# A second feed-forward layer with one level of Strassen's algorithm, in chunks of 768 tokens

### What does this kernel compute?

```python
def reference(**kwargs):
    ...
    attn_out = _attn_ref(**attn_kwargs)
    B, H, S, D = attn_out.shape                       # 4, 8, 576, 64
    x = np.ascontiguousarray(attn_out.transpose(0, 2, 1, 3)).reshape(B * S, H * D)
    x = _moe_ref(x=x, **moe_kwargs)                   # 2304 tokens, 512 -> 768 -> 512
    return _moe2_ref(x=x, **moe2_kwargs)

def _moe2_ref(x, w_in, w_out) -> np.ndarray:          # 2304 tokens, 512 -> 2048 -> 512
    h = x @ w_in
    g = np.maximum(0.01 * h, h)
    return (g @ w_out).astype(np.float32)
```

### What was edited?

The first layer of the second feed-forward is computed with one level of Strassen's algorithm (in Winograd's form): a block of 512x256 weights and one of 512x768 tokens are cut in halves along each axis, and seven products of sums of the blocks stand for the eight products of the blocks. A chunk now has 768 tokens, in two halves of 384. A "quad" is 256 hidden columns for one chunk: seven products of 6 matmuls (2 blocks of the contraction by 3 passes), each of 384 columns, that gather in two PSUM banks. Some of the four results come as the sum of two banks: ScalarE copies one to SBUF and VectorE adds the other. There are 3 chunks of 8 quads. GpSimd forms the sums of the token blocks and of the weight blocks; the sums of the weights, high and low parts, take 14 tiles of 128x256 for each quad, too much for SBUF in all, so they are made in the first chunk, stored to DRAM and read back in the two others. The outputs of a quad (6 blocks of 128 tokens by 2 hidden tiles by 3 passes, of 512 columns) stand between the products of the next quad. The loops over chunks, which were loops of the chip, are now written out. The diff is cut to its core; names of semaphores and buffers that only follow are left out.

```diff
-CH = 384
-NCH = TOK // CH
-NTT = CH // P
-FW = KM * P + DM
 W1W = KM * 3 * P
 NW = 2 * NF1
-EARLY = 6
+EARLY = 4
...
+    put(NM * 4 + 2, ("LX", 0))
+    put(NM * 4 + 3, ("LU", 0))
+    put(NM * 4 + 5, ("B", 0))
+    for n in range(EARLY):
+        put(NM * 4 + 6 + 2 * n, ("X2", 0, n))
+    put(NM * 5 + 4, ("U", 0))
+    put(NM * 5 + 5, ("LU", 1))
+    put(NM * 5 + HG + 1, ("U", 1), *(("LO", f) for f in range(4)))
+    put(NG - 1, ("O", 0), ("O", 1))
...
+CH = 768
+HALF = CH // 2
+NCH = TOK // CH
+NTT = CH // P
+NP = 7
+NQ = NF2 // 2
+NQT = NCH * NQ
+U_DMAS = (16, 32)
+X2_POOL = (1, 3, 5)
+X2_BLOCK = (0, 5, 1, 2, 3, 4, 5)
+TILES = (3, 4, 5, 0, 1, 2)
+PARTS = ((0, 0), (1, 1), (0, 1), (1, 0))
...
+            def load_tokens(c):
+                if c == 0:
                     sp.wait_ge(att_done, JOBS)
                     sp.wait_ge(combined, COMBINED[NU])
-                if f == EARLY:
+                    for i in range(2):
+                        sp.wait_ge(y_stored[i], 16 * KM * 3 // 2 + CREDIT)
+                else:
+                    sp.wait_ge(x2_lo_dve, x2_low(c - 1, NP - 1)[1])
+                    sp.wait_ge(x2_lo_pool, x2_low(c - 1, X2_POOL[-1])[1])
+                    if c > 1:
+                        sp.wait_ge(out_stored, 16 * NTT * (c - 1) + CREDIT)
...
+            def load_quad(q):
+                if q:
+                    sp.wait_ge(u_split, q)
+                sp.dma_start(u_raw.rearrange("p k f e -> p k (f e)"),
+                             v_in[:, 2 * q * P:2 * (q + 1) * P].rearrange("(k p) n -> p k n", p=P)).then_inc(u_loaded, 16)
+            def store_quad(q):
+                sp.wait_ge(u_split, q + 1)
+                for place, kept in u_places(q):
+                    sp.dma_start(kept, place).then_inc(u_stored[q % 2], 16)
+            def reload_quad(quad):
+                sp.wait_ge(l1_done, NP * (quad - 1))
+                if quad == NQ:
+                    for i in range(2):
+                        sp.wait_ge(u_stored[i], U_DMAS[i] * NQ // 2)
+                for place, kept in u_places(quad):
+                    sp.dma_start(place, kept).then_inc(u_reloaded[quad % 2], 16)
+            def load_second(f):
+                if f == 0:
                     sp.wait_ge(mlp_done, NM * (NC1 - 1) + HG)
+                sp.dma_start(o_raw[:, f], v_out[f * P:(f + 1) * P, :]).then_inc(o_loaded[f], 16)
...
+            for f in range(4, NF2):
+                load_second(f)
...
+            for quad in range(NQT):
+                c, q = divmod(quad, NQ)
+                if c == 0:
+                    store_quad(q)
+                    if q + 2 < NQ:
+                        load_quad(q + 2)
+                if quad + 1 >= NQ and quad + 1 < NQT:
+                    reload_quad(quad + 1)
+                if c and q == 0:
+                    store_outputs(c - 1)
+                if q == 1 and c + 1 < NCH:
+                    load_tokens(c + 1)
...
+            def quad_sums(q):
+                a = u_raw.rearrange("p (j k) i e -> p i j k e", j=2)
+                pool.wait_ge(u_loaded, 16 * (q + 1))
+                if q:
+                    pool.wait_ge(u_hi_ready, 3 * q)
+                else:
+                    pool.wait_ge(x_split, sum(SPLITS))
+                nc.gpsimd.tensor_tensor(u_sums[:, 1], a[:, 1, 0], a[:, 1, 1], ALU.add).then_inc(s_ready, 1)
+                nc.gpsimd.tensor_tensor(u_sums[:, 2], a[:, 0, 0], a[:, 1, 0], ALU.subtract).then_inc(s_ready, 1)
+                pool.wait_ge(s_ready, 4 * q + 1)
+                nc.gpsimd.tensor_tensor(u_sums[:, 0], u_sums[:, 1], a[:, 0, 0], ALU.subtract).then_inc(s_ready, 1)
+                pool.wait_ge(s_ready, 4 * q + 3)
+                nc.gpsimd.tensor_tensor(u_sums[:, 3], a[:, 0, 1], u_sums[:, 0], ALU.subtract).then_inc(s_ready, 1)
+            def quad_low(q):
+                for i, (hi, lo, raw) in enumerate(u_pieces(q)):
+                    pool.wait_ge(u_hi_ready, 3 * q + i + 1)
+                    last = nc.gpsimd.tensor_tensor(lo, raw, hi.bitcast(F32), ALU.subtract)
+                last.then_inc(u_split, 1)
...
+                if c == 0 and 1 <= q < NQ - 1:
+                    quad_sums(q + 1)
+                    quad_low(q + 1)
+                if c == 0 and q:
+                    second_low(2 * q)
+                    second_low(2 * q + 1)
+                if q == 0:
+                    tokens_low(c, 5)
+                if q == 3 and c + 1 < NCH:
+                    token_sums(c + 1)
+                if q == NQ - 1 and c + 1 < NCH:
+                    tokens_low(c + 1, 1)
+                    last_sum(c + 1)
+                    tokens_low(c + 1, 3)
...
+            def product(quad, n):
+                c, q = divmod(quad, NQ)
+                if n == 0:
+                    if c == 0:
+                        pe.wait_ge(u_split, q + 1)
+                    else:
+                        pe.wait_ge(u_reloaded[quad % 2], U_DMAS[quad % 2] * ((quad - NQ) // 2 + 1))
+                if q == 0:
+                    by_pool, count = x2_low(c, n)
+                    pe.wait_ge(x2_lo_pool if by_pool else x2_lo_dve, count)
+                if n == 0:
+                    if quad:
+                        pe.wait_ge(added, 3 * quad)
+                    else:
+                        wait_evacuated(("M", NG - 4))
+                elif n == 1:
+                    if quad:
+                        pe.wait_ge(g_raw_ready, 4 * quad)
+                    else:
+                        wait_evacuated(("M", NG - 3))
+                elif n == 3:
+                    pe.wait_ge(added, 3 * quad + 1)
+                elif n == 6:
+                    pe.wait_ge(added, 3 * quad + 2)
                 else:
+                    pe.wait_ge(copied, 3 * quad + {2: 1, 4: 2, 5: 3}[n])
+                whi, wlo = u_part(quad, n)
+                xhi, xlo = x2_part(n)
+                ps = l1_bank(quad, n in (1, 3, 5))
+                first = n in (0, 1, 3)
+                for k in range(KT):
+                    nc.tensor.matmul(ps, wlo[:, k], xhi[:, k], start=(first and k == 0), stop=False, skip_group_check=True)
+                    nc.tensor.matmul(ps, whi[:, k], xlo[:, k], start=False, stop=False, skip_group_check=True)
+                    last = nc.tensor.matmul(ps, whi[:, k], xhi[:, k], start=False, stop=(k == KT - 1), skip_group_check=True)
+                last.then_inc(l1_done, 1)
+            def outputs(quad, k):
+                c, q = divmod(quad, NQ)
+                tt = TILES[k]
+                half, t = divmod(tt, NTT // 2)
+                if k in (0, NTT // 2):
+                    pe.wait_ge(g_split, 4 * quad + (3 if k == 0 else 4))
+                if k == 0 and c == 0:
+                    pe.wait_ge(o_split, 2 * q + 2)
+                if q == 0 and c:
+                    pe.wait_ge(out_evac_dve if k % 2 else out_evac_act, NTT // 2 * (c - 1) + k // 2 + 1 + CREDIT)
+                ps = l2_bank(tt)
+                for i in range(2):
+                    f = 2 * q + i
+                    ghi, glo = (g_tile(buf, quad, PARTS.index((i, half)))[:, t * P:(t + 1) * P] for buf in (h_hi, h_lo))
+                    nc.tensor.matmul(ps, glo, o_hi[:, f], start=(f == 0), stop=False)
+                    nc.tensor.matmul(ps, ghi, o_lo[:, f], start=False, stop=False)
+                    last = nc.tensor.matmul(ps, ghi, o_hi[:, f], start=False, stop=(f == NF2 - 1))
+                last.then_inc(l2_done, 1)
             pe.wait_ge(combined, COMBINED[NU])
+            for quad in range(NQT):
+                for n in range(NP):
+                    product(quad, n)
+                    if quad == 1 and n == 0:
+                        for g in (NG - 2, NG - 1):
+                            wait_evacuated(("M", g))
+                    if quad and n < NTT:
+                        outputs(quad - 1, n)
+            for k in range(NTT):
+                outputs(NQT - 1, k)
...
+            def copy(quad, i):
+                act.wait_ge(l1_done, NP * quad + (1, 3, 4)[i])
+                if quad:
+                    act.wait_ge(added, 3 * (quad - 1) + (1, 3, 2)[i])
+                nc.scalar.activation(p_copy[i], l1_bank(quad, i == 2), ACT.Copy).then_inc(copied, 1)
+            def leaked(quad):
+                act.wait_ge(l1_done, NP * (quad + 1))
+                if quad:
+                    act.wait_ge(g_raw_ready, 4 * quad)
+                else:
+                    for i in range(2):
+                        act.wait_ge(y_stored[i], 16 * KM * NC1 // 2 + CREDIT)
+                nc.scalar.activation(leak, l1_bank(quad, 0), ACT.Copy, scale=0.01).then_inc(leak_done, 1)
...
+            for quad in range(NQT):
+                c, q = divmod(quad, NQ)
+                after, before = q == 0, q == NQ - 1 and c + 1 < NCH
+                copy(quad, 0)
+                if quad:
+                    g_high(quad - 1, 3)
+                if before:
+                    tokens_high(c + 1, 0)
```

(203 more changed lines are left out.)

196 lines of the change are left out of this document (87 added, 109 removed).

### What does the profiler show before the change?

How to read it: one execution, slowest core, us unless ns; L and a number is a source line. 1 busy time by engine, 2 the same in 40 slices (tenths; PEclk the granted TensorE clock), 3 DMA queues, 4 the chain that set the end, 5 groups by cost and what they waited for, 6 DMA issues and landing times.

```text
span 819.8 us, 13782 instructions
## 1 busy us (share of the span) xinstructions
PE 800.4 (98%) x5614; PEld 731.6 (89%) x5614; DVE 334.7 (41%) x635; ACT 265.2 (32%) x644; POOL 113.5 (14%) x120
## 2 busy tenths in 40 slices
PE   8979899999999999999999999999999999999997
PEld 7868898998999999999999999999989999999996
DVE  6667577666555212212232232232233223223221
ACT  4355434433323121233254232232223223223222
POOL 4576211110010000015045100000000000000000
PEclk9889999999999999999999999999999999999999
DMA  8542332322121032020090020010002002001001
GB/s 288 179 146 70 108 112 95 119 70 81 57 68 35 1 106 93 9 74 1 22 298 20 1 77 0 0 58 18 0 0 77 0 0 77 0 0 38 0 0 38
DMA packets 28268, 49.90 MB, mean 61 GB/s; under 512 B 2241, under 2 KB 17089, under 8 KB 28225
## 3 DMA queue, kind: packets, MB, share of 16 engines
q1 hardware_dynamic: 28224, 49.29, 18.5%
HBM read 39.85 MB, written 9.44 MB: 60 GB/s over the span
## 4 chain that ended last, share of the span: by engine, by line
PE 93%; DVE 4%; issue 1%; ACT 1%; ACTq 0%; DVEq 0%
PE mlp_ps L705 21%; PE mlp_ps L707 20%; PE mlp_ps L706 20%; PE att_ps L784 8%; PE att_ps L786 8%; PE att_ps L785 8%; PE att_ps L694 1%; PE att_ps L607 1%; PE att_ps L655 1%; ACT prob_g L811 1%; PE att_ps L646 1%; PE att_ps L671 1%; PE att_ps L631 1%; DVE row_max L988 1%; PE mlp_ps L736 1%
## 5 line engine op out<-in xcount | busy, mean ns | idle before, releaser
L705 PE MATMUL mlp_ps<-x_hi,wa_lo 128*128 128x432 f32 (+2 forms) x648 | 223.5, 345 | 0.3 <-DVE x_lo L1053 0.3
L707 PE MATMUL mlp_ps<-x_hi,wa_hi 128*128 128x432 f32 (+2 forms) x648 | 219.3, 338 | 0.0
L706 PE MATMUL mlp_ps<-x_lo,wa_hi 128*128 128x432 f32 (+2 forms) x648 | 219.1, 338 | 0.0
L1114 DVE TENSOR_TENSOR h_raw<-mlp_ps,half_max 128x384 f32<-128x384 f32 x96 | 53.6, 558 | 215.5 <-ACT half_max L926 215.5
L705 PEld LDWEIGHTS mlp_ps<-x_hi,wa_lo 128*128 128x128 f32 x648 | 122.8, 190 | 8.7 <-issue 2.7
L706 PEld LDWEIGHTS mlp_ps<-x_lo,wa_hi 128*128 128x128 f32 x648 | 122.8, 190 | 4.5
L707 PEld LDWEIGHTS mlp_ps<-x_hi,wa_hi 128*128 128x128 f32 x648 | 122.7, 189 | 2.2
L926 ACT ACTIVATE half_max<-mlp_ps 128x384 f32<-128x384 f32 x96 | 47.2, 492 | 201.0 <-PE mlp_ps L707 201.0
L1118 DVE TENSOR_TENSOR h_lo<-h_raw,h_hi 128x384 fp32r<-128x384 f32 x96 | 55.6, 579 | 56.8 <-ACT h_hi L921 56.8
L921 ACT ACTIVATE h_hi<-h_raw 128x384 fp32r<-128x384 f32 x96 | 50.4, 525 | 60.0 <-DVE h_raw L1114 60.0
L784 PE MATMUL att_ps<-wa_hi,h_lo 128*128 128x512 f32 x162 | 64.2, 396 | 0.0
(11 more groups left out here) (117 smaller groups left out, 1144.6 us busy)
## 6 DMA issues: line engine op xcount, KB each, us to landing
kq_in<-in_kq SPq DMA_DIRECT2D x14, 576.0 KB, 3.9
v_rows<-in_v_sum SPq DMA_DIRECT2D x16, 288.0 KB
wa_raw<-in_w SPq DMA_DIRECT2D x6, 768.0 KB, 5.6
v_win<-in_v_band SPq DMA_DIRECT2D x12, 384.0 KB, 3.5
x_raw<-y_scratch SPq DMA_DIRECT2D x6, 768.0 KB, 4.7
out<-x_raw SPq DMA_DIRECT2D x18, 256.0 KB, 2.1
y_scratch<-y_out SPq DMA_DIRECT2D x16, 216.0 KB, 2.0
wa_raw<-in_w_in SPq DMA_DIRECT2D x9, 256.0 KB, 4.4
```

Source lines behind the costliest of these rows:

```text
L705: nc.tensor.matmul(ps, wlo, xhi, start=(n == 0), stop=False)
L706: nc.tensor.matmul(ps, whi, xlo, start=False, stop=False)
L707: last = nc.tensor.matmul(ps, whi, xhi, start=False, stop=(n == len(pairs) - 1))
L1114: nc.vector.tensor_tensor(h_raw[:, f % 2, 0:CH], mlp_ps[f % 4][:, 0:CH], half_max[:, f % 2, 0:CH], ALU.max).then_inc(g_raw_ready, 1)
```

### How long did it take before?

| | us |
|---|---|
| time, median of 3 runs | 822.92 (821.44 to 823.11) |
| profiled execution, its time | 821.55 |
| profiled execution, its span | 819.8 |
| TensorE matmuls busy | 800.4 (98%), 5614 instructions |
| VectorE busy | 334.7 (41%) |
| ScalarE busy | 265.2 (32%) |
| GpSimd busy | 113.5 (14%) |
| DMA | 49.90 MB, 61 GB/s in the mean; 298 GB/s in the busiest fortieth of the span (20.5 us) |

### What was expected?

TensorE was taken to set the pace from about 415 us on, by matmul count times spacing: 822.9 - 25.1 for removed matmuls + 3.8 + 3 + 1 for waits, late loads, chunk changes and tail = 805.6, so 805 us; range 799 to 814.

### Did it help?

Run time went down by 0.9%.

The changed kernel takes 814.38 us (median of 4 runs, 813.55 to 816.67) against 822.41 us of the kernel before (4 runs): a ratio of 0.991, 95% interval 0.988 to 0.993. It is faster by 8 us, 1%, where 18 were forecast, and 0.4 us above the upper edge of the range. The profiled execution has a span of 811.8 us, 8.0 less than before.

What follows compares the result with a forecast made beforehand.

Steps and rivals of the forecast that it cites:

- the price of what stands beside the matmuls: Added time in the second feed-forward: 3.8 us of waits in quad 0, 3 us in quads 1 and 2, 1 us for chunk changes and tail.
- 144 matmuls fewer are worth 25.1 us, all on the path: First layer: 1152 matmuls of 384 columns become 1008; at 0.1745 us each, 25.1 us saved, all on the path.
- In quad 0 nothing fills the gaps between the products: 3.8 us: Quad 0: no outputs between products, and copies, token splits 4 to 6 and adds stand in line; 3.8 us of waits.
- The weights of the third quad come late: 3 us: Quads 1 and 2: remaining w_out loads and a 1.8 MB store go ahead of quad 2's weights; 3 us allowed.
- The reloads of 1.8 MB for each quad hide: Weight reloads: 1.8 MB in 15.7 us need 117 GB/s, below the 298 GB/s of the busiest stretch, and should hide.
- Beside a quad VectorE has eleven operations near 0.56 us, which fit: VectorE beside each quad: eleven operations near 0.56 us, 6.2 us in all, fit in the quad's 15.7 us.
- chunk changes and the tail cost 1 us: Changes from chunk to chunk and the kernel's tail: together 1 us added.
- The way in which the forecast said it might end slower: Waits of 0.2 us in 168 products and GpSimd's first-chunk chain 1 us a quad add 42 us, near 840; slower 0.05.

### Why was the prediction wrong?

The forecast was 805 us with a range of 799 to 814; the changed kernel took 814.4 us, 8 us under the kernel before where 18 were forecast. The direction and the gain at the root of it were right; the price of what stands beside the matmuls was not: 7.8 us were forecast for it, and 18.6 us of stops came.

- *144 matmuls fewer are worth 25.1 us, all on the path.* Right. The trace has 5614 matmuls before and 5470 after, steady work goes at the same spacing (498 matmuls in 100 us without idle time), and a version rid of nearly all stops took 797.3 us, 25 us less than the kernel before.
- *In quad 0 nothing fills the gaps between the products: 3.8 us.* Right in kind and size: 3.3 us. The order of its copies and splits was the cause: with another order these waits fell to 0.7 us and the kernel went from 799.6 to 797.3 us.
- *The weights of the third quad come late: 3 us.* Right in kind, too small: 4.7 us. The weights took 12.5 us to land behind 3 MB of the other matrix and a store. With those loads put behind them the two stops went and the kernel took 811.2 us. Another 0.8 us is lost just before, at the outputs of quad 0; the forecast had no term for it, and the moved loads left it as it was.
- *The reloads of 1.8 MB for each quad hide.* Right: in the last chunk, with all of its reloads, no stop of TensorE is over 0.2 us.
- *Beside a quad VectorE has eleven operations near 0.56 us, which fit; chunk changes and the tail cost 1 us.* This is the step that failed. It took the operations of VectorE at the length that they have when GpSimd is idle, as it was in the kernel before from 480 us on, and compared sums of work with the length of a quad. The kernel before had the warning in its trace: its split, 559 ns in the median, took up to 1546 ns near 420 us, where GpSimd worked. VectorE's splits, and its leaky maximum of three of the four results, have two sources in SBUF, and such an operation is held while a GpSimd operation reads SBUF: up to 2.2 us instead of 0.56. The outputs of a quad wait for the last of a chain of these. In three quads GpSimd runs through token blocks of 128x768 at about 2.1 us each just then, and the outputs came 2.2 to 3.0 us late each time: 8.2 us, and 1.6 us more in matmuls at half the clock behind one of these stops. The forecast had 1 us, for chunk changes and the tail together; the tail became 1.2 us shorter.

**The main cause of the measured outcome**: GpSimd's reads of SBUF hold VectorE's two-source operations just ahead of the outputs. Of the 25.1 us that the removed matmuls gave, 18.6 us were lost again in stops, and 8.2 us of these are this cause's, 9.8 us with the stretch at half the clock behind one of them. It is shown from three sides. Three added subtractions on GpSimd in each of six quads of the last chunk, put at that moment, brought six stops of 2.2 us and 833.9 us; memsets there, which write and do not read, brought none and 813.5 us; the same subtractions 8 us earlier in the quad brought none in that chunk and 815.8 us. With GpSimd's token work of the later chunks left out (and their results so not computed) the kernel took 805.3 us, 9.1 us less. With all of it kept, the loads of the weights put first and GpSimd's operations put where VectorE has time, it took 799.6 us, against 811.2 us with the loads alone. That a stretch at half the clock belongs to this cause is not shown: with the token work left out, one came behind a stop of the late weights.

The Trainium skill, SBUF — State Buffer, section "Who interferes with whom", says that a VectorE instruction with two SBUF inputs contends with a GpSimd instruction that reads SBUF, not with one that only writes it. With that rule the traces agree: VectorE's split took 1816 ns in the median beside subtractions, 554 ns beside memsets.

The way in which the forecast said it might end slower, a small wait at every product and a GpSimd chain too long for its quad, did not come: between the products of the last chunk there is no wait, and GpSimd's chain was late for a quad only behind the late weights.

### What carries over to other kernels?

When work is given to GpSimd beside VectorE, do not ask only whether the sums fit: list VectorE's operations with two SBUF sources, find those on the chain that the matmuls wait for, and keep GpSimd's reads away from them. Here, moving GpSimd operations within the chunk removed all three stops; cutting them into thirds made the stops shorter, but GpSimd then waited in its turn and was late elsewhere. And a load that starts a serial chain goes ahead of bulk that is needed later.

### What did the runs show of the hardware that was not expected?

- Where VectorE and GpSimd contend they take turns, one operation each. In the changed kernel, from 413 us on, 22 operations of VectorE on 128x384 took over 0.9 us, and every one of them ended 0.41 to 0.42 us after a GpSimd operation had ended; none was held by a second one. Near 477 us the first split ended at 477.93 us, GpSimd's operation at 477.51; the second at 480.00 us, GpSimd's next at 479.59:

```profile
475.73 2.20 DVE L1435 TENSOR_TENSOR h_lo<-wa_raw,h_hi 128x384 fp32r<-128x384 f32 x1
...
477.85 2.15 DVE L1435 TENSOR_TENSOR h_lo<-wa_raw,h_hi 128x384 fp32r<-128x384 f32 x1
```

GpSimd waits too: of the three equal subtractions that were added in a quad of the last chunk, the first took 1.47 us, and the other two, each begun while a held VectorE operation was ending, 1.78. So a row of GpSimd operations makes each VectorE operation in a chain about as long as one of GpSimd's, here 2.2 us. With operations of 256 columns VectorE began first once, kept its plain 0.96 us, and GpSimd took 3.29 us for what takes 1.82.
- After some of the stops TensorE ran at the lower of its two levels, 1.2 GHz, for 3 to 4 us (granted clock 0.50 from 547 to 550 us): 512 columns every 0.43 us instead of 0.23. This costs about 1.6 us each time. It came after one of the five stops of 2 us and more in the changed kernel, and after three stops of the first two chunks in the run with subtractions early in the quad, which differs from it only in the last chunk. It began from 0 to 1.8 us after the stop had ended. Which stops it follows stays open. Its first rows after the stop of 3.0 us, in the timeline of TensorE in the changed kernel:

```profile
546.50 0.44 PE L1013 MATMUL att_ps<-wa_hi,h_hi 128*128 128x512 f32 x1
546.74 0.63 PE L1011 MATMUL att_ps<-wa_hi,h_lo 128*128 128x512 f32 x1
547.17 0.63 PE L1012 MATMUL att_ps<-wa_lo,h_hi 128*128 128x512 f32 x1
547.59 0.63 PE L1013 MATMUL att_ps<-wa_hi,h_hi 128*128 128x512 f32 x1
```
